# Two mixture layers behind pooled attention: list fill-up rows in front, an early first tile, and shifted loads

### Which function is being tuned?

```python
# attention, B=4, H=8, S=576, head 64; keys and values are means over 8 neighbours (72 keys)
k_p = k.reshape(B, H, 72, 8, 64).mean(axis=3); v_p = v.reshape(B, H, 72, 8, 64).mean(axis=3)
attn = softmax(q @ k_p.T / 8); x = (attn @ v_p) as 2304 rows of 512
# first mixture: 8 experts, hidden 1024, the two best experts of each row
noisy = x @ w_gate + log1p(exp(x @ w_noise)) * noise
top2, top2_w = two largest of noisy, softmax of the two
x = sum over the two: top2_w[k] * relu(x @ w1[e]) @ w2[e]
# second mixture: 4 experts, all rows through each
p = domain_probs / (sum + 1e-9)
out = sum over e: p[:, e] * relu(x @ w1b[e]) @ w2b[e]
```

### What does the change do?

- The 128 fill-up rows stand in front of each list, at its fixed base, and the rows are scattered behind them; a list's first tile begins at a row that makes the list end at a tile's edge. One DMA early in the program fills all eight fronts, in place of eight DMAs at places read from `pad_rows`.
- The first tile's row is read from a register of ScalarE (`first_row`), loaded once the counts are there.
- Low parts of the first expert's weights are made on VectorE, in halves of 1024 columns, at steps 11 to 17 of stage A; those of the last piece behind the table's rows. GpSimd makes none. The high parts move to steps 9, 10, 15, 18.
- `x_sb` has ten row slots, eight before.
- The first query tensor comes in two pieces, the first with 256 columns; the second half of the first values is loaded plainly and added on VectorE, not accumulated by a DMA. The other loads and the pooling are reordered.
- The table of tile rows is computed in fewer steps, and the low part of the first tile stands before the rest of the table.
- Behind stage B, GpSimd waits for the stores of sure tiles and, by the codes, for those of further tiles that exist; ScalarE signals no stores for absent tiles. The first six transposes of stage C alternate between two PSUM banks, and its first scalings and sums are ordered so that tile 0's parts come earlier.

```diff
-XS = 8
+XS = 10
+Q_FIRST = 2 * P
...
-        N_POOL_CONST = 13
-        K_AT, V_AT = {1: 1, 5: 2, 9: 3}, {0: 0, 2: 1, 6: 2, 10: 3}
-        V_BLOCKS_AT = {0: 0, 3: 1, 7: 2, 11: 3}
+        N_POOL_CONST = 14
+        K_AT, V_AT = {2: 1, 6: 2, 8: 3}, {4: 1, 7: 2, 9: 3}
+        V_BLOCKS_AT = {0: 0, 4: 1, 8: 2, 11: 3}
+        HIGH_AT = {9: 0, 10: 1, 15: 2, 18: 3}
+        LOW_AT = {11: (0, 0), 12: (0, 1), 13: (1, 0), 15: (1, 1), 16: (2, 0), 17: (2, 1)}
...
+        def x2_bank(t):
+
+            return 6 if t < 6 and t % 2 else 7
...
                 if i == 0:
                     sp.dma_start(kv[:, 3, 0:K_HALF], k[b][:, K_HALF:2 * K_HALF]).then_inc(k_rest_in, 16)
-
-            def q_load(b):
-                sp.dma_start(q_sb[:, b // 2, :, SEQ * (b % 2):SEQ * (b % 2) + SEQ],
-                             q[b].rearrange("p (m t) -> p m t", m=4)).then_inc(q_in[b], 16)
+                if i == 1:
+                    sp.dma_start(kv[0:QR, 4, :], v[b][:, V_HALF:2 * V_HALF]).then_inc(v_rest_in, 16)
+
+            def q_load(b, first=0, end=SEQ, signal=None):
+                sp.dma_start(q_sb[:, b // 2, :, SEQ * (b % 2) + first:SEQ * (b % 2) + end],
+                             q[b].rearrange("p (m t) -> p m t", m=4)[:, :, first:end]).then_inc(signal or q_in[b], 16)
 
             kv_load(0, 0)
-            q_load(0)
+            q_load(0, end=Q_FIRST, signal=q_first_in)
             kv_load(0, 1)
             sp.dma_start(wg[:, :, :], w_gates.rearrange("p (c e) -> p c e", c=KD)).then_inc(wg_in, 16)
             kv_load(1, 0)
+            q_load(0, first=Q_FIRST)
...
+            kv_load(2, 0)
+            kv_load(2, 1)
             q_load(2)
-            kv_load(2, 0)
+            kv_load(3, 0)
             load_raw(0, 0, 0, None)
+            kv_load(3, 1)
             q_load(3)
-            kv_load(2, 1)
             load_raw(1, 0, 1, None)
-            kv_load(3, 0)
-            kv_load(3, 1)
+            sp.dma_start(prob[:, :, :], probs.rearrange("p (s e) -> p s e", s=NT)).then_inc(prob_in, 16)
+
+            sp.dma_start(x_sorted.rearrange("(e c) d -> e c d", e=EXPERTS)[:, 0:P, :].rearrange(
+                "e (c t) d -> e c (t d)", t=2), w1[0].rearrange("(e c) f -> e c f", e=EXPERTS)).then_inc(fronts_in, 16)
             load_raw(2, 0, 2, 1)
             load_raw(3, 0, 3, 1)
-            sp.dma_start(prob[:, :, :], probs.rearrange("p (s e) -> p s e", s=NT)).then_inc(prob_in, 16)
             sp.dma_start(y_sorted[SURE_TILES * P:TILES_B * P, :],
                          w1[0].rearrange("a (b d) -> (a b) d", d=D)).then_inc(y_filled, 16)
-
-            sp.wait_ge(pad_ok, 1)
-            for e in range(EXPERTS):
-                row = sp.value_load(pad_row[0:1, e:e + 1], min_val=0, max_val=EXPERTS * CAP - P)
-                sp.dma_start(x_sorted[bass.ds(row, P), :], w1[0, 0:P // 2, :].rearrange("a (b d) -> (a b) d", d=D)
-                             ).then_inc(pads_out if e else pad_out, 16)
...
-            kv_add(0, 1)
-            kv_add(1, 0)
-            kv_add(1, 1)
-            kv_add(2, 0)
-            low_first(0)
-            kv_add(2, 1)
-            kv_add(3, 0)
-            kv_add(3, 1)
-            low_first(1)
+            for b in range(1, BATCH):
+                kv_add(b, 0)
+                kv_add(b, 1)
             for g in range(len(GROUPS)):
                 scatter(g)
-            low_first(2)
-            low_first(3)
...
-            pool.wait_ge(y_out[0], 16 * TILES_B // 2)
-            pool.wait_ge(y_out[1], 16 * TILES_B // 2)
+
+            tail = [load_code(pool, j) for j in range(SURE_TILES, TILES_B)]
+            pool.wait_ge(y_out[0], 16 * SURE_TILES // 2)
+            pool.wait_ge(y_out[1], 16 * SURE_TILES // 2)
+            for j in range(SURE_TILES, TILES_B):
+                with pool.If(tail[j - SURE_TILES] // 16 % 2 > 0):
+                    pool.wait_ge(y_out[j % 2], 16 * (j // 2 + 1))
...
-                if t >= 1:
-                    pe.wait_ge(x2T_hi, t)
-                    pe.wait_ge(x2T_lo, t)
+                before = t - 1 if t < 6 else t
+                if before >= 1:
+                    pe.wait_ge(x2T_hi, before)
+                    pe.wait_ge(x2T_lo, before)
...
+            act.wait_ge(first_ok, 1)
+            row = act.value_load(first_row[0:1, 0:1], min_val=0, max_val=EXPERTS * CAP - P)
+            act.wait_ge(fronts_in, 16)
             for i in range(XS):
                 act.wait_ge(xs_out[i], 32 * len(range(i, NT, XS)))
-            act.wait_ge(pad_out, 16)
-            x_load(0, 0)
+            act.dma_start(xg[:, 0, :], x_sorted[bass.ds(row, P), :]).then_inc(xg_in[0], 16)
...
-                    with act.Else():
-                        act.sem_inc(y_out[u % 2], 16)
 
             x_hi(0, 0)
-            act.wait_ge(pads_out, 16 * (EXPERTS - 1))
...
-                then(dve.scalar_tensor_tensor(
-                    out=place[:, 0:n, :], in0=eidx[:, :].rearrange("p (s e) -> p s e", s=1).to_broadcast([P, n, EXPERTS]),
-                    scalar=float(CAP), in1=rank_cols[:, 0:EXPERTS * n].rearrange("p (s e) -> p s e", s=n),
-                    op0=ALU.mult, op1=ALU.add))
+                then(dve.tensor_tensor(
+                    place[:, 0:n, :], base8[:, :].rearrange("p (s e) -> p s e", s=1).to_broadcast([P, n, EXPERTS]),
+                    rank_cols[:, 0:EXPERTS * n].rearrange("p (s e) -> p s e", s=n), ALU.add))
...
+            def low_half(r, half):
+
+                at = slice(1024 * half, 1024 * half + 1024)
+                hi = wall[:, 0, r // 2, 0, 2048 * (r % 2):2048 * (r % 2) + 2048]
+                lo = wall[:, 0, r // 2, 1, 2048 * (r % 2):2048 * (r % 2) + 2048]
+                if half == 0:
+                    dve.wait_ge(split_no, r + 1)
+                d = dve.tensor_tensor(lo[:, at], raw[:, r % 2, at], hi[:, at].bitcast(F32), ALU.subtract)
+                if half:
+                    d.then_inc(raw_used[r % 2], 1)
...
             kv_pool(0, 0)
             max_subtract(0)
+            kv_pool(0, 1)
             for s in range(NT + 2):
                 if s + 1 < NT:
                     max_subtract(s + 1)
-                if s == 0:
-                    kv_pool(0, 1)
                 if 1 <= s <= NT:
                     post(s - 1)
                 if s in K_AT:
                     kv_pool(K_AT[s], 0)
...
+                if s in LOW_AT:
+                    low_half(*LOW_AT[s])
...
             dve.wait_ge(cnt_ps, 1)
-            then(dve.scalar_tensor_tensor(out=cnt[:, 4, :], in0=eidx[:, :], scalar=float(CAP), in1=count_cols,
-                                          op0=ALU.mult, op1=ALU.add))
-            dve.tensor_copy(pad_row[:, :], cnt[0:1, 4, :]).then_inc(pad_ok, 1)
+            dve.tensor_scalar(cnt[:, 4, :], count_cols, float(P), None, ALU.add)
             then(dve.tensor_scalar(cnt_i[:, 0, :], count_cols, float(P - 1), None, ALU.add))
             then(dve.tensor_scalar(cnt_i[:, 1, :], cnt_i[:, 0, :], 7, None, ALU.arith_shift_right))
             then(dve.tensor_copy(cnt[:, 0, :], cnt_i[:, 1, :]))
             then(dve.tensor_scalar(cnt[:, 1, :], cnt[:, 0, :], 1.0, None, ALU.max))
-            tiles = cnt[:, 1, :]
-            then(dve.tensor_tensor(sq8[:, :, :], lower8[:, :, :],
-                                   tiles.rearrange("p (o e) -> p o e", o=1).to_broadcast([P, EXPERTS, EXPERTS]),
-                                   ALU.mult))
-            then(dve.tensor_reduce(cnt[:, 2, :], sq8[:, :, :], AX.X, ALU.add))
+            tiles, front = cnt[:, 1, :], cnt[:, 3, :]
+            then(dve.scalar_tensor_tensor(out=front, in0=tiles, scalar=-float(P), in1=cnt[:, 4, :],
+                                          op0=ALU.mult, op1=ALU.add))
+            dve.tensor_copy(first_row[:, :], front[0:1, 0:1]).then_inc(first_ok, 1)
...
+            then(dve.tensor_scalar(cnt[:, 5, 0:EXPERTS - 1], cnt[:, 5, 0:EXPERTS - 1], float(CAP), None, ALU.add))
...
+            dve.tensor_tensor(tab[:, 0, :], t44[:, 5, :], t44[:, 2, :], ALU.mult).then_inc(rows_ok, 1)
+
+            for half in range(2):
+                low_half(3, half)
...
+            x_lo(0, 0)
...
+            combine(0)
             for t in range(3):
-                combine(t)
-            for t in range(3):
+                combine(t + 1)
                 x2_lo(t)
-                combine(t + 3)
+            combine(4)
+            combine(5)
...
-                if i == 0:
-                    dve.wait_ge(kv_in[0], 16)
-                    dve.wait_ge(k_rest_in, 16)
-                    then(dve.tensor_tensor(a[:, 0:K_HALF], a[:, 0:K_HALF], kv[:, 3, 0:K_HALF], ALU.add))
+                if i < 2:
+                    dve.wait_ge(kv_in[i], 16)
+                    dve.wait_ge(v_rest_in if what else k_rest_in, 16)
+                    rest = kv[0:QR, 4, :] if what else kv[:, 3, 0:K_HALF]
+                    then(dve.tensor_tensor(a[:, 0:2 * half], a[:, 0:2 * half], rest, ALU.add))
...
 
             def x2_hi(t):
```

(95 more changed lines are left out.)

44 lines of the change are left out of this document (17 added, 27 removed).

### What does the profiler show before the change?

The page is one execution under the profiler, slowest core; times in us unless marked ns, Lnnn a source line. Parts: engine busy times, 40 slices in busy tenths (PEclk is TensorE's granted clock), DMA queues, the critical chain, the costliest instruction groups (busy, mean ns, idle before and its releaser), DMA issues.

```text
span 1481.4 us, 20982 instructions
## 1 busy us (share of the span) xinstructions
PE 1400.8 (95%) x6897; PEld 1205.2 (81%) x6898; DVE 523.4 (35%) x942; ACT 273.7 (18%) x533; POOL 460.5 (31%) x193
## 2 busy tenths in 40 slices
PE   5893999999999999948999999999999999999999
PEld 4892788888888888838888888888888888888887
DVE  4678222222222222115343343334333343333333
ACT  2650222222222222215311101101110110111010
POOL 1436637447275382037112201220122022202200
PEclk9995999999999999968999999999999999999999
DMA  9926324233242332136000000000000000000002
GB/s 305 295 98 245 100 100 157 71 127 127 71 156 76 122 127 99 44 101 185 29 29 29 29 1 29 28 28 0 28 28 28 0 28 28 24 4 0 0 21 108
DMA packets 50989, 115.05 MB, mean 78 GB/s; under 512 B 4576, under 2 KB 12896, under 8 KB 50784
## 3 DMA queue, kind: packets, MB, share of 16 engines
q1 hardware_dynamic: 32208, 69.42, 13.6%
q0 software_dynamic: 6640, 23.01, 5.3%
q10 hardware_dynamic: 12096, 22.03, 4.6%
HBM read 89.80 MB, written 28.84 MB: 80 GB/s over the span
## 4 chain that ended last, share of the span: by engine, by line
PE 54%; POOL 1%; issue 0%; DVE 0%; DMA 0%; ACT 0%; ACTq 0%; DVEq 0%; POOLq 0%
PE banks L685 27%; PE banks L694 27%; POOL y_pair L476 1%; PE banks L678 1%; DMA y_pair<-y_sorted,y_pos_int 0%; DVE x2T L1292 0%; DVE hD L1297 0%; ACT hD L966 0%; DVE y_pair L1286 0%; DVE acc L1314 0%; ACT y_pair L951 0%; ACTq L918 0%; ACTq L921 0%; DVEq L1285 0%; POOLq L471 0%
## 5 line engine op out<-in xcount | busy, mean ns | idle before, releaser
L1314 DVE SCALAR_TENSOR_TENSOR acc<-banks,prob_norm,acc 128x512 f32<-128x512 f32 x270 | 200.9, 749 | 162.7 <-PE banks L694 161.0
L613 PE MATMUL banks<-expert_w,xT 128*128 (+1 forms) x960 | 232.9, 399 | 3.1 <-DVE xT L1235 3.1
L639 PE MATMUL banks<-expert_w,hT 128*128 (+1 forms) x960 | 227.2, 393 | 2.8 <-issue 2.8
L639 PEld LDWEIGHTS banks<-expert_w,hT 128*128 128x128 f32 x960 | 182.2, 190 | 41.1 <-issue 3.0
L613 PEld LDWEIGHTS banks<-expert_w,xT 128*128 128x128 f32 x960 | 179.9, 191 | 40.6 <-issue 3.5
L685 PE MATMUL banks<-x2T,unit_w_even 128*128 128x460 f32 (+2 forms) x984 | 211.7, 370 | 0.0
L685 PE MATMUL banks<-x2T,unit_w_odd 128*128 128x460 f32 (+1 forms) x960 | 206.8, 370 | 0.0
L694 PE MATMUL banks<-unit_w_even,hD 128*128 128x512 f32 x864 | 204.2, 391 | 0.0
L694 PE MATMUL banks<-unit_w_odd,hD 128*128 128x512 f32 x864 | 203.4, 390 | 0.0
L1297 DVE SCALAR_TENSOR_TENSOR hD<-banks,hD 128x460 fp32r<-128x460 f32 (+2 forms) x162 | 94.6, 626 | 305.9 <-ACT hD L974 294.3
L685 PEld LDWEIGHTS banks<-x2T,unit_w_even 128*128 128x128 f32 x984 | 185.6, 191 | 18.6
(11 more groups left out here) (147 smaller groups left out, 863.0 us busy)
## 6 DMA issues: line engine op xcount, KB each, us to landing
raw_weights<-in_w SPq DMA_DIRECT2D x32, 1024.0 KB, 5.2
x_rows<-x_sorted ACTq DMA_DIRECT2D x44, 256.0 KB, 2.7
y_sorted<-y_rows ACTq DMA_DIRECT2D x40, 256.0 KB, 2.1
raw_weights<-in_w1b SPq DMA_DIRECT2D x16, 512.0 KB, 3.6
raw_weights<-in_w2b SPq DMA_DIRECT2D x16, 512.0 KB, 4.2
qT<-in_q SPq DMA_DIRECT2D x4, 1152.0 KB, 17.4
out<-acc SPq DMA_DIRECT2D x18, 256.0 KB, 2.0
kv_half<-in_k SPq DMA_DIRECT2D x5, 576.0 KB, 10.5
```

What stands on the lines that cost most here:

```text
L613: mm = pe.matmul(bank[n][:, :], xT[:, u % 2, st, c, :], wall[:, bass.ds(slot, 1), 0, mv, FF * c + 512 * n:FF * c + 512 * n + 512], start=( ...
L639: mm = pe.matmul(bank[5 + u % 2][:, :], hT[:, u % 2, st, c, :], wall[:, bass.ds(slot, 1), 1, mv, D * c:D * c + D], start=(t == 0), stop=(t ...
L1314: dve.scalar_tensor_tensor(out=acc[:, t, :], in0=bank[y_bank(odd, t)][:, :], scalar=probn[:, t, bass.ds(e, 1)], in1=acc[:, t, :], op0=ALU. ...
```

### How long did it take before?

| | |
|---|---|
| median of three runs | 1482.51 us (1478.95 to 1486.47) |
| the profiled execution's own time / span | 1483.16 / 1481.4 us |
| TensorE matmul busy in the span | 1400.8 us (95%) |
| TensorE busy, 120 to 160 us | 15.94 of 40 us, granted clock 0.60 |
| TensorE busy, 80 to 120 us | 35.51 of 40 us, granted clock 0.97 |
| TensorE busy, 280 to 840 us | 534.25 of 560 us |
| DMA share, 0 to 40 and 40 to 80 us | 0.99 and 0.85 |
| `x_rows<-x_sorted`, issue to landing | 2.7 us, median |
| `y_sorted<-y_rows`, issue to landing | 2.1 us, median |
| VectorE sum of two 128x1152 float32 operands | 1.36 us |

### Did it help?

The edit hardly moved the run time (-0.34%).

The changed kernel takes 1477.53 us, median of 20 runs (1473.56 to 1482.47), the kernel before 1483.08 us over 20 runs (1478.56 to 1486.47): ratio 0.9966, 95% interval 0.9957 to 0.9975. That is 5.5 us less. The forecast was 15 us less, 1467.5 us, with 1460 to 1475 us as the range.

What follows compares the result with a forecast made beforehand. TensorE was taken to bound nearly all of the span, with gains only where it idles. 1482.5 - 3 (stage A) - 5 (seam A to B) - 5 (seam B to C), and about 2 us for the clock: 1467.5 us, range 1460 to 1475.

Steps and rivals of the forecast that it cites:

- stage A: Start of the kernel up to the count matmul: ends 2 to 4 us earlier, entered in the sum as -3 us.
- 2 us for the clock: Whole kernel: less time at the low clock after a shorter gap, about -2 us.
- seam between stages A and B: Between stages A and B: scatters landing sooner and no VectorE stall, together -5 us.
- seam between B and C: Between stages B and C, TensorE waits of 13.0 and 9.9 us: together -5 us.
- Scatters: Seam A to B: without eight fill-up stores in the queues, scatters land sooner and the load takes 2.7 us: -3 us.
- The stall: Seam A to B: without VectorE's 9.64 us operation, TensorE's 3.12 us wait for the first low part shrinks, about -2 us.
- head start: Head of stage A: shorter first query piece and plain load of the values' second half, -6 us.
- the low halves: Stage A: six halves of low parts on VectorE, 7 us in all, about half into idle time: +3.5 us.
- shorter query load: Start of stage A: first query piece of 256 of 576 columns brings the scores about 2 us forward.
- absent tiles' signals: Seam B to C: no signals for absent tiles, -2 us.
- second bank and the new order: Seam B to C: second bank and earlier first parts, -3 us; the rest is the gathers' own pace.

Runs made afterwards that it cites:

- The head start alone: Kernel before, with first query tensor in two pieces and second half of first values loaded plainly, added on VectorE before the first step: 1484.51 us, ratio 1.0004.

### Why the forecast of 15 us was nearly three times too large

**Main cause.** The forecast took three places where TensorE stood idle, added up what each would give (3 us in stage A, 5 us at each of the two seams) and added 2 us for the clock. The changed kernel is 5.5 us faster (ratio 0.9966). The largest miss is the seam between stages A and B: 5 us were forecast, and it gave nothing, 40.85 us before and 40.80 us after from stage A's last matmul (the "count matmul", which adds up each expert's rows) to the first down matmul. Removing the eight fill-up stores gave nothing, because the same change let the second expert's weight loads into the queues beside the last scatters. With these loads held back until the first rows had landed, and nothing else altered, the stretch fell to 37.9 us, and the kernel kept the 3 us through stage B. The seam between B and C gave about 2 us of 5, and the 2 us for the clock did not come.

**Seam A to B: the step that failed.** The forecast was -3 us from scatters that land sooner without the eight fill-up stores, and -2 us from the end of a stall of VectorE. (The forecast put the last scatter at 131.47 us; that is the start of GpSimd's low part, the last scatter starts at 130.47 us.) In pieces:

- *Scatters: this term failed.* The stores did leave the queues, but the same change frees the raw weight slots earlier: the second expert's loads were issued at 136.6 us before, behind the scatters, and at 109.6 and 124.8 us after, among them. From the last scatter's start to the row load it took 5.7 us before (4.9 us in a second profile of the same code), 5.8 us after, 3.26 us with the loads held. One neighbour in the queues was traded for another.
- *GpSimd's issue.* VectorE's new low halves read two SBUF operands, and beside them GpSimd's indirect DMAs take longer to issue:

```profile
102.65 1.22 DVE L1164 TENSOR_TENSOR expert_w<-raw_weights,expert_w 128x1024 fp32r<-128x1024 f32 x1
102.73 1.99 POOL L413 DMA_INDIRECT x_sorted<-x_sb,pos_int  x1 [0.30 <-issue]
...
122.28 2.34 DVE L1164 TENSOR_TENSOR expert_w<-raw_weights,expert_w 128x1024 fp32r<-128x1024 f32 x2
```

  0.97 us is the usual one; 1.99 us here and 2.31 us beside the last two halves. From the count matmul to the last scatter it grew from 8.8 to 9.4 us.
- *The stall.* The 9.64 us stall went, the first tile's low part moved ahead of the table, and the first up matmul came 1.6 us nearer to the transposes (2.7, was 4.2 us): this term was right, at 1.6 us of 2. But it was spent at the next tile. GpSimd's copy starts 1.7 us behind VectorE's row positions in both kernels. In the changed kernel VectorE makes the pair weights of one more group between those positions and the product of the domain weights. So the product starts 0.16 us behind the copy's start, where before it started 0.32 us ahead of it, and takes 3.52 us for 0.23. TensorE waited 3.05 us for the second tile's low part behind it, and from the first up to the first down matmul it is 20.2 us, 18.9 us before. With that low part put ahead of the weights, the second up matmul came 1.9 us nearer, and TensorE waited 2.31 us for the next low part.

The page "SBUF — State Buffer" of the Trainium skill, section "Who interferes with whom", says that a VectorE instruction with two SBUF inputs contends with a GpSimd instruction that reads SBUF, and one with at most one SBUF input, outside its two-port modes, does not. By that rule the traces agree: 4.56 us for a product of two columns in SBUF, 0.69 us for a subtraction of 512 columns with one input in PSUM, both beside GpSimd's operations.

**Stage A: right in size in the profile, open as a typical value.** The forecast was a head start of 6 us, 3.5 us given back to the low halves, and an end 2 to 4 us earlier. The first rows came 4.7 us earlier: the wait of 5.4 us for the value blocks went, but the shorter query load gave 0.5 us where 2 were forecast. The low halves and what moved with them cost 2.5 us (tile 11 to tile 18: 30.0 us before, 32.5 us after); the profile after ends the stage 4.0 us earlier. But this was an execution whose clock held. With the same code of stage A, six profiles put the count matmul at 115.8, 117.7, 119.9, 122.1, 122.5 and 123.1 us (mean 120.2), two profiles with the old code of it at 121.7 and 123.3 us.

The granted clock parts the six. TensorE idles behind the logits copy while ScalarE makes the second value blocks. VectorE pools these values 16.0 us behind the first rows, by its order of work, so the blocks are made at 41.4 us after and were at 39.2 us before. Moved one step earlier, the pooling waited 2.1 us for the second half of these values, which lands some 12 us after its issue, and TensorE idled longer (4.35 us): the head start ends in this wait either way. Stretches after, and in the kernel with held loads (columns: stretch, length; busy time and count of TensorE's matmuls, weight loads, VectorE, ScalarE, GpSimd; granted clock; DMA share; GB/s):

```profile
40.00:44.00 4.00, 1.82 (x16) 1.49 (x14) 2.80 (x4) 2.56 (x8) 0.00 (x0) 1.00 1.03 268
44.00:48.00 4.00, 4.00 (x39) 3.76 (x37) 1.06 (x3) 1.57 (x5) 0.87 (x1) 1.00 1.06 332
48.00:52.00 4.00, 4.00 (x38) 4.00 (x37) 2.31 (x5) 2.20 (x6) 0.00 (x0) 1.00 1.00 202
```

```profile
40.00:44.00 4.00, 1.87 (x16) 1.61 (x15) 3.35 (x5) 2.01 (x8) 0.00 (x0) 1.00 1.03 281
44.00:48.00 4.00, 3.95 (x21) 3.65 (x22) 0.00 (x0) 1.77 (x3) 0.87 (x1) 0.50 1.05 280
48.00:52.00 4.00, 4.00 (x19) 3.66 (x18) 1.06 (x3) 0.32 (x2) 0.00 (x0) 0.50 1.03 236
```

The same idle time before, 2.18 us in both; then 1.00, the 2.4 GHz level, in one and 0.50, the 1.2 GHz level, in the other, and half as many matmuls. From the first rows to those of tile 11 it is 52.4 us in the first and 57.3 us in the second. The page "TensorE: Matmul & The Clock Gate" of the Trainium skill, Part 1, says that how many matmuls run at the low clock at a kernel's start is run-variable. The two traces agree in kind: whether the low clock follows this wait varies from one execution to the next.

The kernel before isn't free of this. Its two profiles of the old stage A have the low clock at two other places:

```profile
60.00:64.00 4.00, 1.17 (x8) 1.07 (x9) 3.79 (x19) 0.90 (x3) 0.00 (x0) 0.87 1.15 376
64.00:68.00 4.00, 4.00 (x26) 3.92 (x26) 2.75 (x10) 4.00 (x10) 2.19 (x3) 0.70 1.15 485
```

and 0.68 and 0.50 from 24 to 32 us, behind the wait for the value blocks that the change removed; the profile after has 1.00 in all four stretches. From the first rows to those of tile 11 both take 54.7 us. So against the kernel before, an execution with the full clock gains 2.3 us on the way there and one with the half clock loses 2.6 us.

The head start alone, on the kernel before, was worth nothing (ratio 1.0004). Of 6.8 us, 3.9 us went by the sixth tile, with TensorE at 0.50 from 36 to 40 us, and 3.9 us at a sum of VectorE that met GpSimd's low part and took 4.83 us for 0.95.

**Seam B to C: right mechanisms, sizes off.** Forecast were -2 us for the absent tiles' signals and -3 us for the second bank and the new order. The traces give -1.3 us (6.2 to 5.0 us between the last down matmul's end and the first gather) and at most -0.4 us. The first up matmul of stage C did come 2.8 us nearer to the first gather (18.4 to 15.6 us), but GpSimd issues its gathers one every 1.25 us, before and after, and TensorE waited again for a tile that was gathered later, 3.9 us in one wait. So the gain was given back. This part alone on the kernel before gave a ratio of 0.9983 (0.9971 to 0.9995), 2.5 us, in keeping with 1.7 us and not with 5.

**Clock after a shorter gap.** Forecast was -2 us. The gap did not get shorter: TensorE stood 17.5 us before the first transposes of stage B before and 17.7 us after. The low clock lasted as long, too: 0.50 in seven stretches of 4 us in a row, 120 to 148 us before and 112 to 140 us after. At the end of stage B no saving can be laid to the change either: the last down matmuls ran for 8.58 us in the profile before, but for 7.27 us in a kernel with stages A and B as before, and for 5.7 to 7.4 us in the kernels with the change. Only behind the value blocks, where a gap of 5.4 us went, did the low clock go with it (24 to 32 us); that is part of stage A's gain above.

**Sum, and what stays open.** About 2 us from the seam of B and C and, by the means of few profiles, some 2 us from stage A (120.2 against 122.5 us) make 4 of the 5.5 us; the interval of the ratio is 3.7 to 6.4 us. How often the half clock follows the wait at 42 us isn't settled: five of eight profiles with the new order of steps had it at 0.50 for 8 us or so. By the mean granted clock of whole executions, the changed kernel's 8 executions at 0.978 or more took 1474.3 us in the median and the other 12 took 1478.5 us, and its profile is one of the 8; so the profile shows the change in a better light than a typical execution. Moving the loads or the pooling by one step did not remove the wait, and no run did.

### What carries over to other kernels?

Removing a transfer from a crowded stretch gains nothing if the same change frees a buffer whose reload moves into that stretch: list what becomes free earlier, and hold those loads behind the transfer on the path. Moving work between VectorE and GpSimd changes which operations meet: a product of two columns in SBUF took 4.56 us beside one operation of GpSimd, so such operations don't belong ahead of what TensorE waits for. A saving in front of a paced stretch (loads that land late, gathers) is kept only as far as the pace allows, and an idle time of TensorE that is left there can be followed by the half clock, which took 4.9 us here. Where one kernel's executions differ by more than the change is worth, one profile of each doesn't give its size.

### What did the runs show of the hardware that was not expected?

- The same kernel's executions differ by 9 us (1473.6 to 1482.5), and stage A alone by 7 us between profiles of the same code; between two of these profiles the granted clock behind one 2.2 us wait accounts for 4.9 us.
- The indirect scatters of a 128-row tile landed 2.7 us after their issue where the queues were else idle, but 10.5 us (median of eight, 98 to 111 us) in the changed kernel beside a fill of `y_sorted` and two raw weight loads.
- GpSimd's issue of an indirect DMA grew from 0.97 to 1.99 and 2.31 us beside VectorE's subtractions of 1024 columns.
- VectorE operations on two columns in SBUF took 2.13 and 4.56 us beside GpSimd's of 2048 columns, and ended with them.
